# Token routing: running sums inside each round, ties by a running count, one read of both end words, lanes compared tile by tile

### Which function is being tuned?

```python
def _moe_ref(x, w_gate, w1, w2):
    cap = N // E                                   # 3072 // 8
    logits = x @ w_gate
    order = np.argsort(-logits.flatten())
    for idx in order:
        tok, e = (int(idx) // E, int(idx) % E)
        if assigned[tok] >= 0 or counts[e] >= cap:
            continue
        assigned[tok] = e
        counts[e] += 1
    ...
    for e in range(E):
        mask = assigned == e
        h = np.maximum(x[mask] @ w1[e], 0.0)
        out[mask] = h @ w2[e]

def _moe2_ref(x, w_in, w_out):
    h = x @ w_in
    g = h * np.cos(h)
    return g @ w_out
```

### Which lines change?

The proposal's tie between equal logits is broken by a running count along the token's experts (a scan with a reset at each token) instead of weights and a maximum. ScalarE copies the choices row by row in each round, VectorE makes their running sums there, and TensorE their offsets, which stood behind the last round before. The excess is one instruction with an accumulated sum. Both `go_on` words are read into registers at each end of a round. The count's matmul stands behind four transposes instead of eight. The one-hot lanes are compared in 24 instructions with a scalar per partition instead of three with broadcasts. Warming products are added in the searches (`WARM_WAIT`) and made fewer ahead of the first tokens. The parts left out declare tiles and semaphores (`lane` becomes float32) and drop the weights `eweight`.

```diff
--- before.py
+++ after.py
@@ -43,9 +43,10 @@
 
 
     LEVELS = P // E
-    OH_PARTS = 3
-    WARM = 16
-    WARM_TOKENS = 4
+    OH_PART = 6
+    WARM_WAIT = 7
+    WARM = 10
+    WARM_TOKENS = 2
     BANKS = 3
     WARM_COUNT = 4
     WARM_ROUND = 6
...
@@ -184,7 +184,9 @@
         mrow = sb("mrow", [1, 1], where=route)
         scale = sb("scale", [P, 2], where=route)
         Lr = sb("Lr", [P, NT, E], where=route)
-        best = sb("best", [P, 2, NT], where=route)
+        best = sb("best", [P, NT], where=route)
+        nth = sb("nth", [P, NT, E], where=route)
+        by_token = sb("by_token", [P, NT, E], where=route)
         eq = sb("eq", [P, NT, E], where=route)
         ch = sb("ch", [P, NT, E], where=route)
         ch_rows = sb("ch_rows", [P, E, NT], where=route)
...
@@ -425,16 +430,20 @@
 
             r = eng.alloc_register("round_number")
             own = eng.alloc_register("own_number")
-            go = eng.alloc_register("go")
+            go = [eng.alloc_register("go"), eng.alloc_register("go_fine")]
+
+            def ask():
+                for kind in range(2):
+                    eng.reg_load(go[kind], go_on[0:1, kind:kind + 1])
             eng.reg_mov(r, 2)
+            ask()
             for kind in range(2):
                 eng.reg_mov(own, 1)
-                eng.reg_load(go, go_on[0:1, kind:kind + 1])
-                with eng.While(lambda: eng.snap(go) > 0):
+                with eng.While(lambda: eng.snap(go[kind]) > 0):
                     bodies[kind](eng.snap(r, min_val=1, max_val=MAX_ROUNDS), eng.snap(own, min_val=1, max_val=MAX_ROUNDS))
                     eng.reg_add(r, r, 1)
                     eng.reg_add(own, own, 1)
-                    eng.reg_load(go, go_on[0:1, kind:kind + 1])
+                    ask()
             return eng.snap(r, min_val=1, max_val=MAX_ROUNDS)
 
 
...
@@ -790,6 +798,8 @@
 
 
             def expand(r):
+                act.wait_ge(ch_set, r)
+                nc.scalar.copy(ch_rows[:], by_row(ch)).then_inc(rows_set, 1)
                 act.wait_ge(v_set, r)
                 for i in range(BANKS):
                     nc.scalar.copy(bank(Vx, BANKS + i), expanded(BANKS + i)).then_inc(vx_act_set, 1)
@@ -1012,25 +1022,28 @@
             then(nc.vector.tensor_reduce(hi[:, 0:1], flat(L), AX.X, ALU.max))
             then(nc.vector.tensor_reduce(hi[:, 1:2], flat(L), AX.X, ALU.min))
             nc.vector.scalar_tensor_tensor(hi[:, 2:3], hi[:, 1:2], -1.0, hi[:, 0:1], ALU.mult, ALU.max).then_inc(max_set, 1)
+            nc.vector.memset(by_token[:], 1.0).then_inc(by_token_set, 1)
             dve.wait_ge(max_turned, 1)
             nc.vector.tensor_reduce(mrow[:], mt_ps, AX.X, ALU.max).then_inc(max_one, 1)
+            dve.wait_ge(by_token_set, 1)
+            nc.vector.memset(by_token[:, :, 0:1], 0.0).then_inc(by_token_set, 1)
             dve.wait_ge(max_spread, 1)
             then(nc.vector.tensor_scalar(scale[:, 0:1], ms_ps, 1.0 / 0.49, 1e-30, ALU.mult, ALU.max))
             then(nc.vector.reciprocal(scale[:, 1:2], scale[:, 0:1]))
             then(nc.vector.tensor_scalar(flat(Lr), flat(L), scale[:, 1:2], 1.5, ALU.mult, ALU.add))
             then(nc.vector.tensor_scalar(flat(Lr), flat(Lr), 1.5, None, ALU.subtract))
 
-            def propose():
-
-                then(nc.vector.tensor_reduce(best[:, 0, :], Lr[:], AX.X, ALU.max))
-                then(nc.vector.tensor_tensor(eq[:], Lr[:], over_experts(best[:, 0, :]), ALU.is_equal))
-                then(nc.vector.tensor_tensor(eq[:], eq[:], over_tokens(eweight[:]), ALU.mult))
-                then(nc.vector.tensor_reduce(best[:, 1, :], eq[:], AX.X, ALU.max))
-                then(nc.vector.tensor_tensor(ch[:], eq[:], over_experts(best[:, 1, :]), ALU.is_equal))
+            def propose(r):
+
+                then(nc.vector.tensor_reduce(best[:], Lr[:], AX.X, ALU.max))
+                then(nc.vector.tensor_tensor(eq[:], Lr[:], over_experts(best[:]), ALU.is_equal))
+                then(nc.vector.tensor_tensor_scan(flat(nth), flat(by_token), flat(eq), 0.0, ALU.mult, ALU.add))
+                nc.vector.scalar_tensor_tensor(ch[:], nth[:], 1.0, eq[:], ALU.is_equal, ALU.mult).then_inc(ch_set, 1)
+                dve.wait_ge(ch_set, r)
 
             def prepare(r):
 
-                propose()
+                propose(r)
                 nc.vector.scalar_tensor_tensor(V[:], ch[:], -0.5, Lr[:], ALU.add, ALU.min).then_inc(v_set, 1)
                 with nc.allow_low_precision("counts up to 24 are exact in bfloat16"):
                     dve.wait_ge(v_set, r)
@@ -1039,14 +1052,16 @@
                 for i in range(1, BANKS):
                     nc.vector.tensor_copy(bank(Vx, i), expanded(i)).then_inc(vx_set, 1)
                 dve.wait_ge(counted, r)
-                then(nc.vector.tensor_scalar(excess[:], cnt_ps[0:1, :], float(CAP), 0.0, ALU.subtract, ALU.max))
-                then(nc.vector.tensor_reduce(left[:, 0:1], excess[:], AX.X, ALU.add))
+                then(nc.vector.tensor_scalar(excess[:], cnt_ps[0:1, :], float(CAP), -float(E * CAP), ALU.max, ALU.add, accum_out=left[:, 0:1]))
                 nc.vector.scalar_tensor_tensor(go_on[:, 0:1], left[:, 0:1], left[:, 1:2], left[:, 0:1], ALU.not_equal, ALU.mult)
                 nc.vector.tensor_copy(go_on[:, 1:2], left[:, 0:1]).then_inc(go_on_set, 1)
+                dve.wait_ge(rows_set, r)
+                with nc.allow_low_precision("counts up to 24 are exact in bfloat16"):
+                    nc.vector.tensor_tensor_scan(flat(pre), flat(reset), flat(ch_rows), 0.0, ALU.mult, ALU.add).then_inc(last_set, 1)
                 dve.wait_ge(go_on_set, r)
-                then(nc.vector.tensor_copy(left[:, 1:2], left[:, 0:1]))
 
             then(nc.vector.memset(left[:], 0.0))
+            dve.wait_ge(by_token_set, 2)
             prepare(1)
 
             def a_round(kind, passes, r, own):
@@ -1093,7 +1108,7 @@
                 nc.vector.tensor_tensor(weighed[:], bit[:], next_thr[:, 1:2], ALU.mult).then_inc(weighed_set[0], 1)
                 dve.wait_ge(theta_spread[0], own)
 
-            NEXT_STEPS, FINE_STEPS = 10, 15
+            NEXT_STEPS, FINE_STEPS = 6, 11
 
             def count_steps(kind, steps_in, own):
                 step_sem[0] = vec_round[kind]
@@ -1101,6 +1116,7 @@
                 steps[0] = 0
 
             def reject(r):
+                nc.vector.tensor_copy(left[:, 1:2], left[:, 0:1])
                 then(nc.vector.tensor_tensor(below[:], Lr[:], over_tokens(th_ps), ALU.is_lt))
                 then(nc.vector.scalar_tensor_tensor(Lr[:], below[:], -2.0, Lr[:], ALU.mult, ALU.add))
                 prepare(r + 1)
@@ -1136,15 +1152,11 @@
             a_round(2, COARSE, 1, 1)
             reject(1)
             before = steps[0]
-            rounds(dve, (coarse, fine))
+            last_round = rounds(dve, (coarse, fine))
             step_sem[0] = vc
             start[0] = before
             steps[0] = 0
-            then(nc.vector.tensor_copy(ch_rows[:], by_row(ch)))
-            with nc.allow_low_precision("counts up to 24 are exact in bfloat16"):
-                nc.vector.tensor_tensor_scan(flat(pre), flat(reset), flat(ch_rows), 0.0, ALU.mult, ALU.add).then_inc(last_set, 1)
-            dve.wait_ge(last_set, 1)
-            dve.wait_ge(last_offset_done, 1)
+            dve.wait_ge(last_offset_done, last_round)
             then(nc.vector.tensor_tensor(place[:], pre[:].rearrange("p e i -> p i e"), over_tokens(off_ps), ALU.add))
             then(nc.vector.tensor_tensor(place[:], place[:], ch[:], ALU.mult))
             then(nc.vector.tensor_reduce(pos[:], place[:], AX.X, ALU.add))
@@ -1157,10 +1169,8 @@
             nc.vector.tensor_tensor(ohh1[:], tile_row[:, None, :].to_broadcast([P, NT, NT]), first_row[:, :, None].to_broadcast([P, NT, NT]), ALU.is_equal).then_inc(ohh1_set, 1)
             dve.wait_ge(ohh1_set, 1)
             nc.vector.tensor_tensor(ohh[:, :, 0, :], ohh1[:], tile_row[:, :, None].to_broadcast([P, NT, NT]), ALU.mult).then_inc(ohh_tile_set, 1)
-            for part_no in range(OH_PARTS):
-                tiles = slice(part_no * NT // OH_PARTS, (part_no + 1) * NT // OH_PARTS)
-                shape = [P, NT // OH_PARTS, P]
-                nc.vector.tensor_tensor(ohl[:, tiles, :], lanes[:, None, :].to_broadcast(shape), lane[:, tiles, None].to_broadcast(shape), ALU.is_equal).then_inc(ohl_set, 1)
+            for i in range(NT):
+                nc.vector.tensor_scalar(ohl[:, i, :], lanes[:], lane[:, i:i + 1], None, ALU.is_equal).then_inc(ohl_set, 1)
             dve.wait_ge(idx_sum, 1)
             with nc.allow_low_precision("sums of a tile's first row and a lane are whole numbers under N"):
                 nc.vector.tensor_reduce(idx[:], idx_ps.rearrange("p (a i) -> p i a", a=2), AX.X, ALU.add).then_inc(idx_set, 1)
@@ -1324,15 +1334,19 @@
                         for t in range(4):
                             tile = (half * BANKS + i) * 4 + t
```

(24 more changed lines are left out.)

### What did one profiled run look like?

One profiled execution on the slowest core, in us unless ns is written; L12 is line 12 of the kernel. 1 busy time (PEld: TensorE's weight loads), 2 busy tenths in 40 slices (PEclk: granted clock), 3 DMA queues, 4 the chain that ended last, 5 costly groups with the idle time before them and its releaser, 6 DMA issues.

```text
span 857.0 us, 15447 instructions
## 1 busy us (share of the span) xinstructions
PE 793.5 (93%) x5602; PEld 769.1 (90%) x5602; DVE 495.5 (58%) x992; ACT 464.6 (54%) x864; POOL 98.9 (12%) x161
## 2 busy tenths in 40 slices
PE   4988989577699999999999999999999999999995
PEld 4877778476699999999999999999999999999995
DVE  6999999677425642662555266245516634661662
ACT  3666665444626932872494277249417733852542
POOL 1343001000210111002010201200020120001001
PEclk9999999768799999999999999999999999999998
DMA  8987788930174434171444327143422724160000
GB/s 220 269 239 210 231 228 270 220 63 0 34 171 148 88 79 140 46 148 55 147 73 75 127 73 147 55 147 53 94 91 111 138 62 149 31 116 28 1 1 28
DMA packets 27798, 98.64 MB, mean 115 GB/s; under 512 B 4400, under 2 KB 7472, under 8 KB 25840
## 3 DMA queue, kind: packets, MB, share of 16 engines
q0 software_dynamic: 8480, 40.90, 22.5%
q1 hardware_dynamic: 12656, 46.75, 17.4%
q10 hardware_dynamic: 6624, 10.49, 4.6%
HBM read 88.68 MB, written 9.44 MB: 114 GB/s over the span
## 4 chain that ended last, share of the span: by engine, by line
PE 76%; DVE 7%; ACT 1%; issue 1%; POOL 0%; DVEq 0%; ACTq 0%
PE ps L1401 23%; PE ps L1403 23%; PE ps L1402 23%; PE ps L1326 2%; PE ps L1396 1%; PE ps L1408 1%; DVE junk L1084 1%; DVE after L938 1%; ACT junk L824 1%; DVE b L942 0%; DVE ohl L1163 0%; DVE junk L1063 0%; PE ps L1226 0%; PE ps L1246 0%; DVE at L977 0%
## 5 line engine op out<-in xcount | busy, mean ns | idle before, releaser
L1401 PE MATMUL ps<-m_hi,w_hi 128*128 128x384 f32 x384 | 130.6, 340 | 0.2 <-DVE m_lo L1188 0.2
L1403 PE MATMUL ps<-w_hi,h_lo 128*128 128x384 f32 x384 | 129.7, 338 | 0.0
L1402 PE MATMUL ps<-w_lo,h_hi 128*128 128x384 f32 x384 | 129.3, 337 | 0.0
L1402 PE MATMUL ps<-m_lo,w_hi 128*128 128x384 f32 x384 | 129.0, 336 | 0.0
L1401 PE MATMUL ps<-w_hi,h_hi 128*128 128x384 f32 x384 | 128.9, 336 | 0.0
L1403 PE MATMUL ps<-m_hi,w_lo 128*128 128x384 f32 x384 | 128.9, 336 | 0.0
L1175 DVE SCALAR_TENSOR_TENSOR h_lo<-ps,h_hi 128x384 fp32r<-128x384 f32 x64 | 35.7, 557 | 151.6 <-ACT h_hi L850 151.6
L850 ACT ACTIVATE h_hi<-ps 128x384 fp32r<-128x384 f32 x64 | 31.5, 492 | 145.2 <-PE ps L1403 145.2
L1195 DVE TENSOR_TENSOR h_lo<-turn,h_hi 128x384 fp32r<-128x384 f32 x128 | 70.9, 554 | 57.6 <-ACT h_hi L873 57.6
L883 ACT ACTIVATE turn<-ps,quarter 128x384 f32<-128x384 f32 x128 | 73.8, 577 | 45.8 <-PE ps L1403 45.7
L877 ACT ACTIVATE turn<-turn 128x384 f32<-128x384 f32 x128 | 67.5, 528 | 42.4 <-DVE turn L1205 42.4
(11 more groups left out here) (238 smaller groups left out, 1521.9 us busy)
## 6 DMA issues: line engine op xcount, KB each, us to landing
w_lo<-in_w_dram POOLq DMA_DIRECT2D x16, 1536.0 KB, 11.2
w_raw<-in_w_dram SPq DMA_DIRECT2D x14, 1536.0 KB, 7.0
zqk<-in_zqk_dram SPq DMA_DIRECT2D x42, 192.0 KB, 3.5
w_raw<-in_wfirst_dram SPq DMA_DIRECT2D x24, 256.0 KB, 4.0
w_lo<-in_wfirst_dram POOLq DMA_DIRECT2D x2, 3072.0 KB, 19.3
vin<-in_vpad_dram ACTq DMA_DIRECT2D x22, 256.0 KB, 4.0
x_rows<-y ACTq DMA_DIRECT2D x24, 192.0 KB, 3.4
zqk<-in_zqk_dram SPq DMA_DIRECT2D x42, 96.0 KB, 3.1
```

Source lines behind the costliest of these rows:

```text
L1401: nc.tensor.matmul(out, w[0], x[0], start=first, stop=False)
L1402: nc.tensor.matmul(out, w[0], x[1], start=False, stop=False)
L1403: return nc.tensor.matmul(out, w[1], x[0], start=False, stop=last)
```

### How long did it take before?

| What | Value |
|---|---|
| Time, median of 3 runs (lowest to highest) | 861.73 us (860.83 to 863.19) |
| The profiled execution: time, span | 858.76 us, 857.0 us |
| Busy in the span: TensorE, VectorE, ScalarE, GpSimd | 793.5, 495.5, 464.6, 98.9 us |
| Chain of waits: TensorE, VectorE, ScalarE, issue | 76%, 7%, 1%, 1% |
| Starts of the four rejections (below<-Lr,ps) | 174.40, 186.33, 199.08, 210.78 us |
| First product of the experts starts | 237.98 us |
| Granted TensorE clock, 163 to 166.2, 186.5 to 190, 190 to 194, 203 to 205.7 us | 0.71, 0.50, 0.73, 1.00 |
| Granted TensorE clock, 211 to 215, 228 to 233, 233 to 238 us | 0.50, 0.50, 0.99 |

### What did the forecast say?

TensorE's products after 237.98 us were taken to set the end, so earlier first tokens count. Gains less 1 us for late bits, the `left` copy and scan sum to about 6 us: 861.7 becomes 855.8 us, range 851 to 860.5.

### What happened to the run time?

New time over old: 0.9968, so close to no change.

The changed kernel took 857.41 us, the median of 20 runs (855.89 to 861.53), beside 861.31 us for the kernel before (20 runs, 859.26 to 863.48). The ratio is 0.9968 with an interval of 0.9955 to 0.9982: faster by 0.3%, 2.8 us by the ratio and 3.9 us by the medians.

The account below looks back on a forecast made before the run.

Parts of the forecast that it names:

- the six gains: Proposals 1.0 us, last count 1, behind the last round 2, lane comparison 1, warming before first tokens 1.5, ready clock 0.5.
- late bits: In the searches, fourteen added warming passes may end after the bit is ready; with the earlier `left` copy and scan, 1 us lost.
- the experts' products set the end: TensorE products after 237.98 us, untouched by the change, set the end; only an earlier handover of first tokens counts.
- 1 us less in the last count: Last round's count: matmul four transposes earlier and one reduction fewer save about 1 us, in that round alone.
- 2 us less behind the count: Behind the last round: both register reads issued together and the sums made under them save about 2 us.
- five proposals, 0.2 us less each: In each routing proposal a multiply and a reduction become one scan, saving about 0.2 us, 1.0 us in all.
- the lane comparison 1 us shorter: After the routing, 24 small scalar comparisons take 2.4 us in place of 3.49, 1 us less.
- 1.5 us by less warming ahead of the first tokens: Before the first tokens, ten warming products instead of 16 and two between tiles instead of four save about 1.5 us.
- 0.5 us from a steadier clock: Warming added in the searches may save 0.5 us in the round prepared at a granted clock of 0.73.

### Why was the prediction nearly right, and which of its terms were not?

The main cause of the 0.3% is the end of the routing. The last count's matmul comes four transposes earlier, and the running sums and offsets are made inside the round instead of behind it. With that part alone on the old kernel the time ratio was 0.998 (0.9965 to 0.9994), 859.48 us beside 861.45, and the stretch from the last rejection to the first operation on positions fell from 9.66 to 7.74 us. All the other changes but the warming, without that part, gave 1.0013 (0.9998 to 1.0027). Everything without the new warming gave 0.9966 (0.9941 to 0.9991), beside 0.9968 for the whole. So that part shows 0.2% of the 0.32%. The two parts timed apart make 0.9993 and together 0.9966; the intervals are wide enough for both, and what makes up the rest of the 0.32% isn't shown.

Forecast were 855.8 us in 851 to 860.5, by 6 us less; measured were 857.41 us, 3.9 us less by the medians and 2.8 by the ratio. The way and the range held, the size came out at about half. That the range held is in part its width: it reached to 1.2 us under the kernel before, four of the six gains were smaller than forecast or absent, and the 1 us set against them for late bits didn't come. The terms came out like this.

- Forecast: the experts' products set the end, so what counts is how early the first tokens are handed over. This held in kind: 2.53 us less from the first logit reduction to the first token operand, where the terms add up to 6. But the stretch from there to the end wasn't untouched as assumed: it took 620.86 us in place of 619.76.
- Forecast: 1 us less in the last count. This held: from the proposals to both end words (they tell every engine whether the loop goes on) 2.50 us passed in place of 3.46, and 2.51 with the end of the routing changed alone. Most of it is a gain of the half clock: in the round whose transposes ran at full clock in both kernels this step fell only from 2.66 to 2.29 us.
- Forecast: 2 us less behind the count. This is the main step that failed. In the changed kernel the first operation on positions came 3.90 us after the words, 0.43 us more than the 3.47 before. The sums were made under the register reads as forecast, but the offset matmul stands behind 20 transposes of the round, which took 4.08 us, most of them at half clock, and VectorE idled 3.43 us. With the end changed alone, where the same transposes took 2.70 us, 2.52 us passed. With the offset matmuls moved among the transposes it was 2.10 us, so the register reads leave 1.37 us to gain and not 2; but each other round grew by 0.9 us or more and the time was 860.1 us. Reading both end words together gave none of it: with the old end kept, VectorE still idled 2.02 us behind the last round (2.01 before), and in the changed kernel ScalarE started 1.65 us after the words, 1.64 before.
- Forecast: five proposals, 0.2 us less each. A multiply and a reduction, begun 0.39 us apart, became one scan of 0.56 us, and VectorE's proposal is 0.21 us shorter. The step that failed was to count it for every round: with the whole change but the warming, the rounds took 11.92, 12.74 and 11.57 us beside 11.93, 12.75 and 11.70. The early copy of the word `left` takes about 0.07 us of each. In the third round, whose transposes ran at full clock in both kernels, the rest was kept. In the first two, which began them at half clock, the transposes' result came 0.12 us later after the proposals than before; that the clock rises no sooner because the proposals are early is argued, not isolated.
- Forecast: the lane comparison 1 us shorter in 24 small instructions. This was wrong in sign: 0.49 us longer on VectorE, and with the old comparison put back the stretch to the row numbers took 4.09 us in place of 4.50. The small ones take 0.246 us and start about 0.162 us apart for 128 elements (24 starts in 3.98 us), while the large ones handle the same 128 in 0.145 us (3.49 us for 24 tiles). The Trainium skill, "VectorE: DVE Perf Modes", in its section "The TRN2 errata — SBUF-src ops pay a fixed extra latency per instruction", says that many small tiles pay a fixed latency each where one large tile pays it once; this trace agrees in direction, with 0.246 us for an instruction and starts 0.162 us apart beside 0.145 for the same elements in the large one.
- Forecast: 1.5 us by less warming ahead of the first tokens. It was 0.94 us (9.35 to 8.41), and 8.38 us with the warming changed alone. But the four executions with the old warming took 8.80, 8.89, 9.35 and 10.45 us for this stretch and the four with the new 8.36 to 8.41, so beside the better old ones the new warming is worth 0.4 us. With 10 products the TensorE work waits for the gathers (0.68 us ahead of the second tile), so their arrival is the limit. Behind that, the first groups of the experts' products came 1.59 us apart in place of 1.56, which gave back 0.43 us over the first 25 us. All four executions with 10 warming products show it, but so does one of the four with 16, so it isn't shown to come from the warming. The other 0.67 us of the longer last stage lie later and have no cause here.
- Forecast: 0.5 us from a steadier clock, 1 us lost to late bits. The rounds fell by 1.52 us together in the changed kernel, 0.98 of it in the round that the old kernel had run at a granted clock of 0.73 from 190 to 194 us, but its last transposes ran mostly at half clock, which cost 1.16 us more than with the old warming. With the warming changed alone one round took 14.11 us in place of 11.70. So the warming's net isn't settled: alone it gave 0.9986 (0.995 to 1.0021). The late bits weren't seen: at full clock the 14 added passes took 1.81 us beside VectorE's counting pass of 1.82, and the next thresholds came 0.46 us after the bit in place of 0.45.

The executions differ in where the clock falls, even among kernels with the same warming: the three rounds of two kernels with the old warming took 12.17, 12.87, 11.74 and 12.54, 13.86, 12.80 us. The Trainium skill, "TensorE: Matmul & The Clock Gate", in "What's actually happening", says that the place of the ramp varies between runs of one kernel; one profile of each kernel can't show that, but the fall in the unchanged attention (0.72 from 118 to 124 us in the changed kernel's execution, 1.00 before) agrees with it.

### What carries over to other kernels?

Work made early in a loop so that it is ready at its exit has to stand early in the order of every engine that touches it: here the sums were ready at 219.15 us, and their offset came at 222.54 because TensorE first finished transposes that nobody needed in that round. What is moved up instead stands in the way of every other round, so price it times the rounds. And count a shorter chain on one engine only in rounds where that chain ends last: here 0.2 us on VectorE showed, less the 0.07 us of the moved copy, in the round whose TensorE work ran at full clock, and in none that began at half clock. A single profile is a weak judge of such steps: one stretch that no edit touched moved by up to 1.65 us between executions (8.80 to 10.45).

### What did the runs show of the hardware?

- Two register reads of neighbouring words, issued together, cost at the loop's exit what one read in each of two loops did: 2.02 us of idle time on VectorE beside 2.01, 1.65 us from the words to ScalarE's next work beside 1.64.
- Added work on TensorE did not hold the clock here. After 10.03 us busy out of 11.68 us the granted clock still fell, and the next 9.08 us ran at 0.62 on the mean. Twenty-four float32 transposes of 128x128 then took 5.3 us in place of 2.9.
- The same first stage, with the same code, ended 3.33 and 4.16 us later in two of the eight profiled executions than in the old kernel's: it lost about 2 us in the first 35 us at a granted clock of 1.00, and 1.6 us at a fall of the clock near 120 us.
- In five of the eight profiled executions the first experts' products ran 2% slower (1.59 us a group beside 1.56) for about 25 us at a granted clock of 1.00. What slows them is open.
